# Rows of six tokens a partition for q and k of the first six pairs of heads, flipped 64 columns at a time

### What is the reference?

```python
q_d = q.reshape(B, H, S // 4, 4, D).mean(axis=3)      # k_d, v_d alike
out_d = sm_attn(q_d, k_d, v_d)                        # scale, softmax, times v_d
mask = np.abs(pos[:, None] - pos[None, :]) < 4
scores = np.where(mask, scale * q @ k.T, -1e9)
out = np.repeat(out_d, 4, axis=2) + softmax(scores) @ v
x = out in rows of tokens, 8 heads * 64 features
u = x + real(fft(fft(x, axis=1), axis=2))
x = u + relu(layer_norm(u) @ w_ch1) @ w_ch2           # 512 -> 2048 -> 512
h = conv3(relu(x @ w_in)); y = (h * sigmoid(h)) @ w_out
```

### What does the change do?

Partition p of `qk_in` holds tokens 6p to 6p+5 instead of tokens p, 96+p, ..., and the two heads stand one after the other instead of side by side. Each tile of 96 tokens is flipped in two instructions of 64 weight columns: the first head by a transpose to partitions 0 to 63 of `T`, the second by a plain product with the identity to partitions 64 to 127. The copies from `T` to `qkT` put the tokens back in their order: they read along 96 neighbouring values and write at a step of six.

```diff
-    q_v = q.rearrange("b (c two) (t p) d -> (b c) two p t d", two=2, p=QT)
-    k_v = k.rearrange("b (c two) (t p) d -> (b c) two p t d", two=2, p=QT)
+    q_v = q.rearrange("b (c two) (p t) d -> (b c) p two t d", two=2, p=QT)
+    k_v = k.rearrange("b (c two) (p t) d -> (b c) p two t d", two=2, p=QT)
...
-        qk_in = sb("qk_in", [QT, 2, NT, 2, Dh])
+        qk_in = sb("qk_in", [QT, 2, 2, NT, Dh])
...
         def halves(which):
-            return qkT[:, which, :].rearrange("p (g k) -> p g k", g=2)
+            return qkT[:, which, :].rearrange("p (q g j) -> p g j q", g=2, j=HT)
+
+        def flipped():
+            return T[:, :, 0:HS].rearrange("p g (j q) -> p g j q", j=HT)
...
-                    sp.dma_start(qk_in[:, 0, :, h, :], q_v[n][h]).then_inc(q_loaded, 16)
+                    sp.dma_start(qk_in[:, 0, h], q_v[n][:, h]).then_inc(q_loaded, 16)
...
-                    sp.dma_start(qk_in[:, 1, :, h, :], k_v[n][h]).then_inc(k_loaded, 16)
+                    sp.dma_start(qk_in[:, 1, h], k_v[n][:, h]).then_inc(k_loaded, 16)
...
             def flip_tiles(which):
                 for t in range(NT):
                     g, j = divmod(t, HT)
-                    tile = qk_in[:, which, t].rearrange("p two d -> p (two d)")
-                    last = nc.tensor.transpose(T[:, g, QT * j:QT * j + QT], tile, ident[0:QT, 0:QT])
+                    cols = slice(QT * j, QT * j + QT)
+                    nc.tensor.transpose(T[0:Dh, g, cols], qk_in[:, which, 0, t], ident[0:QT, 0:QT])
+                    last = nc.tensor.matmul(T[Dh:P, g, cols], qk_in[:, which, 1, t], ident[0:QT, 0:QT], start=True, stop=True)
                 return last
...
-                nc.scalar.copy(halves(0), T[:, :, 0:HS]).then_inc(q_kept, 1)
+                nc.scalar.copy(halves(0), flipped()).then_inc(q_kept, 1)
...
-                nc.vector.tensor_copy(halves(1), T[:, :, 0:HS]).then_inc(k_kept, 1)
+                nc.vector.tensor_copy(halves(1), flipped()).then_inc(k_kept, 1)
```

### What did one profiled run look like?

One profiled execution on the slowest core, in us unless ns is written; L12 is line 12 of the kernel. 1 busy time (PEld: TensorE's weight loads), 2 busy tenths in 40 slices (PEclk: granted clock), 3 DMA queues, 4 the chain that ended last, 5 costly groups with the idle time before them and its releaser, 6 DMA issues.

```text
span 803.0 us, 14912 instructions
## 1 busy us (share of the span) xinstructions
PE 784.8 (98%) x5900; PEld 698.5 (87%) x5900; DVE 445.5 (55%) x842; ACT 289.1 (36%) x841; POOL 273.7 (34%) x363
## 2 busy tenths in 40 slices
PE   8999999999999999999999999999999999999997
PEld 8778889999999998887888988888889899898996
DVE  6789866563855556565412231313138976487663
ACT  5746543363345122331311221222124533444332
POOL 2894883477355561220200731332501300000000
PEclk9999999999999999999999999999999999999999
DMA  7875623254060121021050110020200010100102
GB/s 172 214 169 111 139 48 62 47 113 93 16 133 19 56 85 46 1 69 63 1 218 5 34 47 19 1 66 0 66 1 2 1 53 1 65 2 0 54 1 65
DMA packets 102765, 47.35 MB, mean 59 GB/s; under 512 B 83856, under 2 KB 93096, under 8 KB 102696
## 3 DMA queue, kind: packets, MB, share of 16 engines
q1 hardware_dynamic: 100840, 42.01, 20.6%
q10 hardware_dynamic: 1856, 4.39, 1.4%
HBM read 37.99 MB, written 8.40 MB: 58 GB/s over the span
## 4 chain that ended last, share of the span: by engine, by line
PE 76%; DVE 1%; DMA 1%; issue 0%; ACT 0%; SPq 0%; DVEq 0%
PE banks L966 17%; PE banks L945 17%; PE banks L1063 13%; PE banks L1080 12%; PE banks L923 5%; PE banks L907 4%; PE banks L866 2%; PE banks L808 1%; DMA w2braw<-in_moe_w_ch 1%; PE banks L735 1%; PE banks L768 1%; PE banks L835 1%; PE banks L792 1%; PE banks L988 0%; PE banks L754 0%; PE banks L780 0%
## 5 line engine op out<-in xcount | busy, mean ns | idle before, releaser
L1523 DVE SCALAR_TENSOR_TENSOR hw<-banks,hw 128x512 fp32r<-128x512 f32 (+1 forms) x40 | 25.5, 638 | 143.0 <-ACT hw L1207 143.0
L945 PE MATMUL banks<-unw,w1bH 128*128 128x512 f32 (+1 forms) x320 | 90.7, 368 | 0.0
L966 PE MATMUL banks<-hw,w2bH 128*128 128x512 f32 (+1 forms) x320 | 90.7, 368 | 0.0
L1207 ACT ACTIVATE hw<-banks 128x512 fp32r<-128x512 f32 (+1 forms) x40 | 22.2, 555 | 148.6 <-PE banks L945 148.5
L1063 PE MATMUL banks<-x2H,wiL 128*128 128x288 f32 x256 | 75.4, 295 | 0.0
L1063 PE MATMUL banks<-x2L,wiH 128*128 128x288 f32 x256 | 75.4, 295 | 0.0
L1063 PE MATMUL banks<-x2H,wiH 128*128 128x288 f32 x256 | 75.4, 294 | 0.0
L1885 POOL TENSOR_TENSOR accw<-accw,rstd_bc 128x512 f32<-128x512 f32 (+1 forms) x20 | 23.2, 1185 | 130.7 <-DVE accw L1540 50.4
L966 PEld LDWEIGHTS banks<-hw,w2bH 128*128 128x128 f32 x320 | 58.1, 189 | 10.1
L945 PEld LDWEIGHTS banks<-unw,w1bH 128*128 128x128 f32 x320 | 58.0, 189 | 10.1
L945 PE MATMUL banks<-unw,w1bL 128*128 128x512 f32 (+1 forms) x160 | 58.8, 368 | 0.0
(11 more groups left out here) (210 smaller groups left out, 2097.3 us busy)
## 6 DMA issues: line engine op xcount, KB each, us to landing
v_grp<-in_v SPq DMA_DIRECT2D x16, 288.0 KB
v_win<-in_v SPq DMA_DIRECT2D x32, 122.5 KB
out<-ostage SPq DMA_DIRECT2D x15, 256.0 KB, 2.4
accw<-acc_dram SPq DMA_DIRECT2D x7, 512.0 KB, 4.2
qk_blk<-in_q SPq DMA_DIRECT2D x40, 72.0 KB, 2.9
qk_blk<-in_k SPq DMA_DIRECT2D x40, 72.0 KB, 2.3
w1araw<-in_moe_w_ch SPq DMA_DIRECT2D x4, 512.0 KB, 5.8
w2araw<-in_moe_w_ch SPq DMA_DIRECT2D x4, 512.0 KB, 5.2
```

The source lines that it names most:

```text
L945: last = nc.tensor.matmul(wide_bank(m)[:, width(k)], w[wp][:, t, P * m:P * m + P], unw[:, SLOT[t], xp, width(k)], start=(t == 0 and i == 0 ...
L966: last = nc.tensor.matmul(acc_bank(d)[:, width(k)], w[wp][:, m, P * d:P * d + P], h_wide(p)[:, m % 2, xp, width(k)], start=(m == 0 and i = ...
L1207: nc.scalar.activation(h_wide(p)[:, m % 2, 0, cols], wide_bank(m)[:, cols], ACT.Relu).then_inc(hwH_ok, 1)
L1523: nc.vector.scalar_tensor_tensor(h[:, m % 2, 1, cols], wide_bank(m)[:, cols], 0.0, h[:, m % 2, 0, cols].bitcast(F32), ALU.max, ALU.subtrac ...
```

### What were the times without the change?

| | |
|---|---|
| time, median of three runs | 805.99 us (803.06 to 807.35) |
| profiled execution: own time, span | 805.17 us, 803.0 us |
| granted TensorE clock, mean over the span | 0.997 |
| TensorE products (PE) busy | 784.8 us (98%), 5900 instructions |
| TensorE weight loads (PEld) busy | 698.5 us (87%) |
| VectorE, ScalarE, GpSimd busy | 445.5, 289.1, 273.7 us |
| flips of q and k, L721, first to last start | 5.0 to 53.7 us |
| DMA packets | 102765, 83856 of them under 512 B |
| DMA busy, first four slices of 20 us, in tenths | 7, 8, 7, 5 |

### What did the forecast say?

The prediction took TensorE to bound the kernel, busy 784.8 of 803.0 us. Loads -0.4, flips +0.6 and copies +0.6 summed to +0.8 us, near 807 us; it named 807.2 us, range 803.5 to 812.8.

### Did it help?

Run time went up by 5.8%.

The change makes the kernel slower: 852.37 us (median of four runs, 851.21 to 853.6) against 806.02 us, a ratio of 1.0583 with a 95% interval of 1.0558 to 1.0608, or about 46 us.

The account below looks back on a forecast made before the run.

Parts of the forecast that it names:

- Two halves side by side should cost what one full flip costs: Flips: two 64-column halves cost one full flip, plus some 50 ns at a group's end, 0.6 us over 12 groups.
- The slower side: Flips: transpose and plain product not side by side, twelve 93 ns steps a group, 6.7 us, ending at 812.7; one in four.
- No more than 0.05 us each: Copies from T to qkT, written at a step of six: at most 0.05 us more each, 0.6 us on the chain.
- That they land sooner: Loads of q and k: 1536-byte packets shrink the 3.2 us from issue to landing; gain at most about 0.4 us.

### Why was the prediction wrong?

**The main cause.** The prediction added up +0.8 us, named 807.2 us (its sum gives 806.8) and gave 812.8 as the upper end; the kernel takes 852.4. The new flips put a transpose and a product, each of 64 weight columns, in turn: eleven changes in a group (the six tiles of one tensor of one pair), twelve groups. At such a change the next instruction starts late: 0.20 us after the transpose, where it follows after 0.08 us between two instructions of full width. With the same transposes and products only sorted, six transposes and then the six products, the kernel took 818.97 us instead of 852.37: 33 us of the 46 hang on the order alone.

What is changed over was settled by three more kernels. Transposes and products in turn, all of 128 columns, ran without gaps (0.30 us a tile, 821.75 us in all). Products of 64 columns that alternate between the lower and the upper half did, too (42 ns an instruction, 813.1 us). Plain products of 128 and of 64 columns in turn had the gaps again (0.70 us a tile, 875.25 us). So a change of width is enough by itself, and neither the change of kind at full width nor that of the half is. In the changed kernel both kinds have 64 columns; there the change of width comes in because a transpose of 64 columns behaves as one of full width. Traces show this where flips meet other work: after a product of 128 columns a transpose of 64 started after 0.11 us and a product of 64 after 0.21 us, after a product of 64 columns they started after 0.23 and 0.12 us. What inside TensorE takes the time at a change is not shown.

The Trainium skill, TensorEngine Tiling (Array Packing), Key Properties, says it so: "Changing tiling mode (not just tile) drains the TensorE". By that rule the trace agrees: with one transpose and one product in turn, the product started 0.20 us after the transpose with 64 columns each and 0.08 us after it with 128 each. The same page excludes the transpose mode for FP32 input from column tiling, which fits that the transpose of 64 columns behaves as one of full width.

**Where the 33 us lie.** At the full clock a group took 3.12 us in turn and 1.82 us sorted, so 12 x 1.3 = about 16 us are the gaps themselves. The rest, about as much again, is the clock: over the 101 us with the flips its mean was 0.79 of 2.4 GHz, about 42 us at 1.2 GHz, where a group took 4.9 us and the 36 instructions of a pair's scores 2.37 us instead of 1.32. By the group's two times, 42 us at 1.2 GHz hold 42 x (1 - 3.12 / 4.9) = about 15 us of loss. Sorted, with the same instructions, the mean clock was 1.00 over the stretch with the flips. That split is an estimate from the rows; the clock was not varied by itself. The other 13 us of the 46 are what the sorted kernel still loses to its longer groups (1.82 us against 0.71) and its longer copies; their shares in it were not separated.

**"Two halves side by side should cost what one full flip costs."** This is the step that failed. It was read from the product with v, sixteen rows of 64 columns in 0.69 us, as if these were sixteen products. In these traces a plain product of four-byte data is two instructions, so they were eight, and all of them had one width. Read so, the same rows give 62 ns a product and 124 ns for two halves, twice what was taken. Even two halves of one kind cost more than one full flip: all by products, a group took 1.21 us against 0.71, about 6 us for twelve.

The change of width itself did stand in the rows of the kernel before and was not read: in the third pair the last of six full-width flips starts at 20.29 + 5 x 0.093 = 20.755 us, and the product with v, of 64 columns, at 20.96, 0.2 us later instead of 0.09. There it came once a group, and with no experiment it could as well have been a wait.

**The slower side.** The prediction named it, a transpose and a product that do not run side by side, but priced it as twelve steps of 93 ns, 6.7 us, with one chance in four. It left the step from one instruction to the next at the 93 ns of flips among themselves. In the changed kernel a tile takes 0.51 us for its three instructions and a group 3.12 us instead of 0.71: 12 x 2.41 = 29 us at the full clock, and the lower clock comes on top.

**The copies.** "No more than 0.05 us each" was wrong by about ten times: written at a step of six values, a copy takes 1178 ns on either engine instead of 639 (ScalarE) and 758 (VectorE). With flips of full width and the new copies the kernel took 813.83 us, ratio 1.0116; with the old copies as well, which leave the tokens in another order, 806.56 us, ratio 1.0021. So the longer copies cost about 0.95%, or 7.6 us, with what they do to the clock: in the profiled execution of the former (815.31 us) it was at the lower level for about 14 us of the flips, which by a group's two times is 14 x (1 - 3.12 / 4.9) = about 5 us, an estimate. The copy of q is in the chain from the flip of q to the flip of k, which in the third pair waited 0.73 us for it instead of 0.17. The Trainium skill, SBUF — State Buffer, section on Door 1, names lines of 16 bytes and a penalty for each access that crosses to a new one; steps of 24 bytes do so each time, and the 1178 ns agree in direction.

**The loads.** That they land sooner was right: from issue to landing passed 2.6 us instead of 3.2 for q. What it was worth is not shown. No flip of the changed kernel waited for a load, where one had waited 0.4 us, but neither did one in the kernel with flips doubled at full width, whose loads come in pieces of 256 bytes: flips that take longer leave more time for the loads as well.

### What carries over to other kernels?

Before small products are put next to other work on TensorE, look at how many columns of the array each uses: here instructions of one width followed each other after 0.08 us, two widths in turn only after 0.2. Sorting the same instructions by width was worth 33 us. A transpose of 64 columns is to be counted as one of full width until rows show otherwise. Read a pitch for a new sequence only from rows that hold the same mixture, and check how many rows one product makes. Gaps like these are to be priced with the clock: here the lower clock that came with them about doubled what they cost, by the estimate above.

### What was not expected of the hardware?

- Two products of 64 weight columns in different halves overlap better than those in one: 42 ns an instruction when the halves alternate (flips by products only), 86 ns when six in a row go to the upper half (sorted flips); both have 96 x 64 weights and 96 columns.
- TensorE fell to 1.2 GHz in a stretch in which its rows show it busy for 94 of 101 us. In the changed kernel the clock first fell at about 11.8 us; in the flips ahead of that, from 5.0 us on, TensorE was busy longer than in the kernel with flips by products only, which kept 2.4 GHz, but with far fewer instructions. First the changed kernel, then that one (PE and PEld busy first, the clock after POOL):

```profile
5.00:11.80 6.80, 6.24 (x39) 3.77 (x37) 0.75 (x1) 1.19 (x1) 0.00 (x0) 1.00 0.22 72
```

```profile
5.00:11.80 6.80, 5.73 (x100) 4.98 (x100) 3.07 (x4) 1.18 (x1) 0.00 (x0) 1.00 0.45 127
```

  So more idle time, as the rows count it, did not come before this fall. In the stretch with the flips, the full-width flips with the longer copies had the lower level for about 14 us; the flips by products only and the flips doubled at full width did not have it in their profiled executions.
- ScalarE and VectorE, which need 639 and 758 ns for the copy of neighbouring values, need the same 1178 ns when they write at a step of 24 bytes.
